# Block transposes on VectorE for the q, k and output tiles, and the elu's rounding moved to ScalarE, in an attention and feed-forward kernel

**Trace summary.** The page is one execution under the profiler, slowest core; times in us unless marked ns, Lnnn a source line. Parts: engine busy times, 40 slices in busy tenths (PEclk is TensorE's granted clock), DMA queues, the critical chain, the costliest instruction groups (busy, mean ns, idle before and its releaser), DMA issues.

```text
span 709.1 us, 9708 instructions
## 1 busy us (share of the span) xinstructions
PE 695.4 (98%) x3451; PEld 613.9 (87%) x3451; DVE 521.7 (74%) x833; ACT 475.2 (67%) x659; POOL 69.7 (10%) x105
## 2 busy tenths in 40 slices
PE   7999999999999999999999999999999999999997
PEld 5665799888899999999999999999999989999996
DVE  4898999998998888789775978788877774442000
ACT  6999699899877487888877548888876632331000
POOL 4432100001110000001010000001101000000000
PEclk9999999999999999999999999999999999999999
DMA  6356377898688675566566375558574446566542
GB/s 145 78 149 163 125 239 261 258 293 270 214 248 256 212 226 194 172 224 191 179 170 209 112 231 198 159 165 263 166 217 136 170 154 221 211 233 251 209 177 79
DMA packets 120543, 138.79 MB, mean 196 GB/s; under 512 B 70840, under 2 KB 96272, under 8 KB 114352
## 3 DMA queue, kind: packets, MB, share of 16 engines
q1 hardware_dynamic: 116304, 130.93, 57.4%
q0 software_dynamic: 3264, 7.02, 3.4%
q10 hardware_dynamic: 928, 0.23, 0.1%
HBM read 107.39 MB, written 30.76 MB: 195 GB/s over the span
## 4 chain that ended last, share of the span: by engine, by line
PE 84%; DVE 11%; issue 2%; ACT 2%; DMA 1%; SPq 0%; POOL 0%; DVEq 0%; POOLq 0%; ACTq 0%
PE acc_ps L450 19%; PE acc_ps L449 19%; PE acc_ps L451 19%; PE o_ps L401 4%; PE s_ps L380 4%; PE s_ps L386 4%; PE o_ps L422 3%; PE o_ps L426 3%; DVE w_pair L884 2%; PE t_ps L364 2%; DVE prob_lo L765 2%; PE acc_ps L533 2%; DVE e_sb L865 1%; DVE q_los L746 1%; PE den_ps L440 1%
## 5 line engine op out<-in xcount | busy, mean ns | idle before, releaser
L449 PE MATMUL acc_ps<-g_hi,w_pair 128*128 128x448 f32 x384 | 141.0, 367 | 0.0
L450 PE MATMUL acc_ps<-g_lo,w_pair 128*128 128x448 f32 x384 | 140.8, 367 | 0.0
L451 PE MATMUL acc_ps<-g_hi,w_pair 128*128 128x448 f32 x384 | 140.7, 366 | 0.0
L449 PE MATMUL acc_ps<-x_hi,w_pair 128*128 128x448 f32 x379 | 139.7, 369 | 1.0 <-DVE e_sb L865 1.0
L451 PE MATMUL acc_ps<-x_hi,w_pair 128*128 128x448 f32 x379 | 138.8, 366 | 0.0
L450 PE MATMUL acc_ps<-x_lo,w_pair 128*128 128x448 f32 x379 | 138.8, 366 | 0.0
L625 ACT ACTIVATE prob<-s_ps,tanh_scale 112x896 f32<-112x896 f32 x78 | 78.2, 1002 | 20.4 <-PE s_ps L386 20.3
L628 ACT ACTIVATE prob<-prob,cap_sb 112x896 f32<-112x896 f32 x84 | 87.8, 1046 | 2.7
L674 ACT ACTIVATE e_sb<-acc_ps 128x448 f32<-128x448 f32 x64 | 34.6, 541 | 78.9 <-PE acc_ps L451 66.1
L765 DVE TENSOR_TENSOR prob_lo<-prob,prob_hi 112x896 fp32r<-112x896 f32 x72 | 78.1, 1084 | 1.9 <-ACT prob_hi L636 1.6
L449 PEld LDWEIGHTS acc_ps<-x_hi,w_pair 128*128 128x128 f32 x379 | 71.2, 188 | 8.6 <-DVE w_pair L884 1.3
(11 more groups left out here) (90 smaller groups left out, 1088.0 us busy)
## 6 DMA issues: line engine op xcount, KB each, us to landing
w_pair<-w_split SPq DMA_DIRECT2D x48, 768.0 KB, 4.9
w_pair<-w_split SPq DMA_DIRECT2D x36, 1024.0 KB, 5.0
w_split<-w_pair SPq DMA_DIRECT2D x16, 768.0 KB, 5.2
w_split<-w_pair SPq DMA_DIRECT2D x12, 1024.0 KB, 7.8
w_raw<-in_moe_w_in SPq DMA_DIRECT2D x16, 384.0 KB, 3.9
w_raw<-in_moe_w_out SPq DMA_DIRECT2D x12, 512.0 KB, 5.8
qk_nat<-in_q SPq DMA_DIRECT2D x48, 112.0 KB, 3.1
v_nat<-in_v SPq DMA_DIRECT2D x48, 112.0 KB, 3.1
```

Source lines behind the costliest of these rows:

```text
L449: nc.tensor.matmul(acc[:, 0:S], wh, rows_hi(a), start=first and a == 0, stop=False)
L450: nc.tensor.matmul(acc[:, 0:S], wh, rows_lo(a), start=False, stop=False)
L451: last = nc.tensor.matmul(acc[:, 0:S], wl, rows_hi(a), start=False, stop=final and a == blocks[-1])
```

**Starting point.**

| what | value |
|---|---|
| median of the timed runs | 713.03 us |
| the profiled execution's own time | 710.93 us |
| span of the profiled execution | 709.1 us |
| PE, PEld, DVE, ACT, POOL busy | 98%, 87%, 74%, 67%, 10% |
| granted TensorE clock over the span | 0.999 |
| chain that ended last: PE, DVE, ACT, DMA | 84%, 11%, 2%, 1% |
| DMA packets; of them under 512 B | 120543; 70840 |
| queue 1 (SyncE's loads and fetches), share of 16 DMA engines | 57.4% |
| DVE: low part of q, two 64x448 passes a head (L746) | 618 ns each |
| DVE: high part of the elu (L868), 64 passes | 394 ns each, 25.2 us |
| DVE: copy of a turned output tile (L878), 24 passes | 689 ns each, 16.5 us |
| ACT: high part of q (L611, L613), one or two 64x448 passes a head | 526 to 528 ns each |
| ACT: exp of the elu (L676), 64 passes of 128x448 | 578 ns each |
| ACT: copy of an output tile (L683), 24 passes | 531 ns each |

**Task.**

```python
scores = np.matmul(q, k.transpose(0, 1, 3, 2)) / np.sqrt(64)
scores = cap * np.tanh(scores / cap)
attn = np.exp(scores - scores.max(-1, keepdims=True))
attn = attn / (attn.sum(-1, keepdims=True) + 1e-09)
x = np.matmul(attn, v).transpose(0, 2, 1, 3).reshape(4 * 448, 768)
h = x @ moe_w_in
g = np.where(h > 0.0, h, np.exp(np.minimum(h, 0.0)) - 1.0)
out = g @ moe_w_out
```

**Modification.** VectorE transposes 32x32 blocks within a 128-partition tile. For q, k and the output tiles the change has the DMA gather rows in 14 interleaved groups (pieces of 32 floats for q and the output), so that one VectorE instruction per tile makes the turned tile; the TensorE transposes, ScalarE's output copy, GpSimd's doubling of q and one of VectorE's two q passes go. q is loaded twice over, into both halves of the partitions; k of two heads is turned at once. The elu's high part is formed on ScalarE and its low part on VectorE, each placed one task later in its engine's order. Stores of batches 0 to 2 move from GpSimd's queue to SyncE's.

```diff
-    q_t = q.rearrange("b h (p c) d -> b h p c d", c=NT)
-    k_t = k.rearrange("b h (p c) d -> b h p c d", c=NT)
-    v_t = v.rearrange("b h (p c) d -> b h p c d", c=NT)
+    q_t = q.rearrange("b h (i t) (a j) -> b h a i t j", t=BLOCKS, j=BLK)
+    k_t = k.rearrange("b h (i t) d -> b h i (t d)", t=BLOCKS)
+    v_t = v.rearrange("b h (c p) d -> b h p c d", c=NT)
-    out_t = out.rearrange("(b p c) m -> b p c m", b=B, c=NT)
+    out_t = out.rearrange("(b i t) (c r j) -> b r i t c j", b=B, t=BLOCKS, r=QUADS, j=BLK)
...
+        def q_quad(eng, n, r, loaded):
+            return eng.dma_start(q_nat[n % 2][r * BLK:(r + 1) * BLK, :, :],
+                                 q_t[n // H, n % H, r % 2]).then_inc(loaded, 16)
+        def k_quad(eng, n, r):
+            at = BLK * (1 - r % 2)
+            return eng.dma_start(k_nat[r * BLK:(r + 1) * BLK, at:at + BLOCKS * D],
+                                 k_t[n // H, n % H]).then_inc(k_loaded, 16)
+        def store_batch(eng, m, r):
+            return eng.dma_start(out_t[m, r].rearrange("i t c j -> i (t c) j"),
+                                 y_rows[r * BLK:(r + 1) * BLK, :, :, :].rearrange("i t c j -> i (t c) j"))
...
# SyncE, for every head of batches 1 to 3 (loads three heads ahead)
-                        load_qk(n + 3)
+                        load_q(n + 3)
+                        load_k(n + 3)
...
+                    if b > 1 and 1 <= s <= QUADS:
+                        sp.wait_ge(y_rows_ready, (b - 1) * CO)
+                        store_batch(sp, b - 2, s - 1).then_inc(out_stored, 16)
...
# TensorE
-                    if H < n < TOTAL - 1:
-                        transpose_qk(n + 1)
-                    elif item[0] == "yt":
-                        turn(b - 1, item[1])
...
# ScalarE
-                nc.scalar.copy(k_stack[i][D:P, :], turned[D:P, 0:S]).then_inc(k_hi_ready, 1)
-                last = nc.scalar.copy(q_his[i][0:D, :], turned[0:D, 0:S])
-                if n >= H:
-                    last = nc.scalar.copy(q_his[i][D:P, :], turned[0:D, 0:S])
+                nc.scalar.copy(k_stack[i][mine, :], k_cols_of(n)[mine, 0:S]).then_inc(k_hi_ready, 1)
+                act.wait_ge(q_turned, n + 1)
+                nc.scalar.copy(q_his[i][:, :], q_cols(n)[:, 0:S]).then_inc(q_hi_ready, 1)
...
-            def copy_y(m, c):
-                nc.scalar.copy(y_cols[c % 2][:, :], acc_ps[c % 2][:, 0:S]).then_inc(y_copied, 1)
+            def round_hidden(b, items):
+                for item in items:
+                    if item[0] == "h":
+                        act.wait_ge(g_sum_ready, (b - 1) * KF + item[1] + 1)
+                        nc.scalar.copy(g_hi[:, item[1], :], e_sb[item[1] % 2][:, :]).then_inc(g_hi_ready, 1)
...
                     round_prob(2 * n)
+                    round_hidden(b, plan[s][0])
                     gap(b, plan[s][1])
                     soft_exp(2 * n + 1)
+                    round_hidden(b, plan[s][1])
                     round_prob(2 * n + 1)
...
# VectorE
+            def turn_q(n):
+                nc.vector.transpose(q_cols(n)[:, 0:S].rearrange("p (t i) -> p t i", i=BLK), q_nat[n % 2][:, :, :]).then_inc(q_turned, 1)
+            def turn_k(p):
+                rows = k_nat[:, BLK:BLK + BLOCKS * D].rearrange("p (t e) -> p t e", e=D)[:, :, 0:BLK]
+                keys = k_cols_of(2 * p)[:, 0:S].rearrange("p (c e t) -> p t c e", c=NT, t=BLOCKS)
+                nc.vector.transpose(keys, rows).then_inc(k_turned, 1)
...
-                for rows in (slice(0, D), slice(D, P)):
-                    last = nc.vector.tensor_sub(q_los[i][rows, :], turned[0:D, 0:S],
-                                                q_his[i][0:D, :].bitcast(F32))
-                last.then_inc(q_lo_ready, 1)
+                nc.vector.tensor_sub(q_los[i][:, :], q_cols(n)[:, 0:S], q_his[i][:, :].bitcast(F32)).then_inc(q_lo_ready, 1)
+                if 0 < n < TOTAL - 1:
+                    turn_q(n + 1)
+                    if n % 2 == 1:
+                        turn_k((n + 1) // 2)
...
-                nc.vector.tensor_copy(g_hi[:, t, :], e[:, :]).then_inc(g_hi_ready, 1)
-                dve.wait_ge(g_hi_ready, a + 1)
-                nc.vector.tensor_sub(g_lo[:, t, :], e[:, :], g_hi[:, t, :].bitcast(F32)).then_inc(g_ready, 1)
+            def low_hidden(b, items):
+                for item in items:
+                    if item[0] == "h":
+                        t = item[1]
+                        dve.wait_ge(g_hi_ready, (b - 1) * KF + t + 1)
+                        nc.vector.tensor_sub(g_lo[:, t, :], e_sb[t % 2][:, :], g_hi[:, t, :].bitcast(F32)).then_inc(g_ready, 1)
-            def copy_rows(m, c):
-                dve.wait_ge(y_turned, m * CO + c + 1)
-                nc.vector.tensor_copy(y_rows[:, :, c * P:(c + 1) * P],
-                                      acc_ps[c % 2][0:T, :].rearrange("p (t c) -> p t c", t=NT)).then_inc(y_rows_ready, 1)
+            def turn_rows(m, c):
+                dve.wait_ge(chunk_done, m * CHUNKS + KF + 2 * c + 2)
+                nc.vector.transpose(y_rows[:, :, c, :],
+                                    acc_ps[c % 2][:, 0:S].rearrange("p (t i) -> p t i", i=BLK)).then_inc(y_rows_ready, 1)
```

More of the change, by code:

```diff
@@ L46 @@
 GAPS = (
-    [[[("yt", -1), ("h", 0)], [("h", 1)], [("h", 2)]]]
+    [[[("h", 0)], [("h", 1)], [("h", 2)]]]
     + [[[("h", t)], [("h", t + 1)], [("h", t + 2)]] for t in (3, 6, 9, 12)]
@@ L57 @@
 LAST_GAPS = GAPS[:-1] + [[quarters(18, 1), quarters(19, 1), quarters(20, 4) + [("yt", CO - 1)]]]
+BLK = 32
+BLOCKS = S // BLK
+QUADS = P // BLK
 COMPACT = 4
@@ L111, in attention_feed_forward @@
         ident = sb("ident", [P, P])
-        qk_nat = [sb(f"qk_nat{i}", [T, NT, 2, D]) for i in range(2)]
+        q_nat = [sb(f"q_nat{i}", [P, BLOCKS, BLK]) for i in range(2)]
+        k_nat = sb("k_nat", [P, BLK + BLOCKS * D])
+        k_cols = sb("k_cols", [P, S])
         v_nat = [sb(f"v_nat{i}", [T, NT, P]) for i in range(2)]
@@ L141, in attention_feed_forward @@
         g_lo = sb("g_lo", [P, KF, S], F32R)
-        y_cols = [sb(f"y_cols{i}", [P, S]) for i in range(2)]
-        y_rows = sb("y_rows", [T, NT, DM])
+        y_rows = sb("y_rows", [P, BLOCKS, CO, BLK])
         t_ps = pb("t_ps", [P, 512])
@@ L158, in attention_feed_forward @@
         ident_ready = sem("ident_ready")
-        qk_loaded = [sem(f"qk_loaded{i}") for i in range(2)]
+        q_loaded = [sem(f"q_loaded{i}") for i in range(2)]
+        q_first_loaded = [sem(f"q_first_loaded{i}") for i in range(2)]
+        k_loaded = sem("k_loaded")
         v_loaded = [sem(f"v_loaded{i}") for i in range(2)]
-        qk_transposed = sem("qk_transposed")
+        q_turned = sem("q_turned")
+        k_turned = sem("k_turned")
         k_hi_ready = sem("k_hi_ready")
@@ L165, in attention_feed_forward @@
         q_lo_ready = sem("q_lo_ready")
-        q_doubled = sem("q_doubled")
         scores_ready = sem("scores_ready")
@@ L203, in attention_feed_forward @@
         g_hi_ready = sem("g_hi_ready")
-        y_copied = sem("y_copied")
-        y_turned = sem("y_turned")
         y_rows_ready = sem("y_rows_ready")
@@ L217, in prob_of, with q_cols, k_cols_of, k_rows @@
         def prob_of(s, u, feed):
-            return prob[u] if feed or s % 2 == 0 else y_rows[:, 2 * u:2 * u + 2, 0:S]
+            if feed or s % 2 == 0:
+                return prob[u]
+            flat = y_rows[:, :, :, :].rearrange("p t c j -> p (t c j)")
+            return flat[0:T, 2 * u * S:2 * (u + 1) * S].rearrange("p (j s) -> p j s", j=2)
         def scores_of(m):
             return acc_both if m < FIRST and m % 2 else s_ps
-        def turned_of(n):
-            return den_ps if n < H and n % 2 else t_ps
+        def q_cols(n):
+            return o_ps[0] if n == 1 else t_ps
+        def k_cols_of(n):
+            return den_ps if n < H else k_cols
+        def k_rows(n):
+            return (slice(0, D), slice(D, P)) if n % 2 == 0 else (slice(D, P), slice(0, D))
+        def q_quad(eng, n, r, loaded):
[5 more added lines that the diff above has]
+                                 k_t[n // H, n % H]).then_inc(k_loaded, 16)
         def recips_before(p):
@@ L245, in v_cols, with store_tile @@
             return slice(0, D) if i == 0 else slice(D, P)
+        def store_batch(eng, m, r):
+            return eng.dma_start(out_t[m, r].rearrange("i t c j -> i (t c) j"),
+                                 y_rows[r * BLK:(r + 1) * BLK, :, :, :].rearrange("i t c j -> i (t c) j"))
+        def store_tile(eng, m, c, r):
+            return eng.dma_start(out_t[m, r, :, :, c], y_rows[r * BLK:(r + 1) * BLK, :, c, :])
         def w_cols(w):
@@ L261, in _, with load_q, load_k @@
         def _(sp):
[L262 to L267, removed]
+            def load_q(n):
+                wait(sp, q_turned, n - 1)
+                for r in range(QUADS):
+                    q_quad(sp, n, r, q_loaded[n % 2])
+            def load_k(n):
+                if n % 2 == 0:
+                    wait(sp, k_turned, n // 2)
```

(136 more changed lines are left out.)

**Estimate beforehand.** TensorE was taken to bound the kernel from about 180 us, with engines and DMA sharing the limit from 100 to 180. Transposes -22, ScalarE +5 and late data +4 gave -13 us: 700 us, within 687 to 721.

**Outcome.** Run time went up by 8.0%.

The kernel after takes 769.82 us (median of 4 runs, 768.03 to 770.83) against 712.96 us before (4 runs beside them): a ratio of 1.0803, 95% interval 1.0787 to 1.0819. It is 8% slower; 700 us was forecast. The profiled execution's span went from 709.1 to 767.3 us, by 58.2 us.

What follows compares the result with a forecast made beforehand.

Steps and rivals of the forecast that it cites:

- 4 us of late data: Charge for DMA loads landing late, as q and output pieces raise its share to about 0.9 mid-kernel, past 1 near 160 us.
- The gain of the transposes: Transposes taken from TensorE where it is the limit: 13 us for about 34 heads, 9 us for 24 output tiles.
- The price of 0.39 us for four transposes: A head's four TensorE transposes: 0.31 us of held stream, estimated 0.39 with the slower start of the product after.
- The count of 34 heads: About 34 heads lie where TensorE is the limit, so removing their transposes gives 13 us.
- The price of a piece: DMA time per small piece, about 40 ns, from at most 1.3 us for 28 pieces an engine.
- The prediction's rival: Small pieces delay weights queued behind them, 5 us transfers becoming over 12; 0.8 us stall over 36 heads: 725 us; slower: 0.21.
- 5 us for the elu's rounding: Second batch's hidden stage, where ScalarE also rounds weights: 1.2 us more a head costs some 5 us over five heads.

**Why the prediction was wrong.**

**The main cause.** The change left SyncE no lead for k. The second half of each pair's k was issued at the start of the very task in which VectorE turns it, behind four loads of q (4.6 us in the longest wait). SyncE itself came to that issue late: in the second batch's tasks it was held until VectorE's last weight step of the task before, in the first attention until PE's products had freed the buffer of v. The turn of k waited 71.8 us for its load; PE stood behind it, and its clock fell to the lower level. With the second half issued one task earlier, beside the first, and nothing else changed, the kernel took 705.1 us instead of 769.8: 64.7 us from when two loads are issued.

**The step that failed** is the charge of "4 us of late data" for the DMA. The prediction priced the loads by pieces and share, as if each were still issued as far ahead of its use as before. It says nothing of the lead. The new lines `load_q(n + 3)` and `load_k(n + 3)` look like the old `load_qk(n + 3)`, but the use has moved: head `n + 3` of k was used two tasks later before, and is used in the same task after. In place of the 4 us the runs showed 71.8 us of waits at the turn of k and 64.7 us of time. The profile before could not show the wait, only the conditions for it: loads and weights in one queue in program order, and SyncE held by VectorE's weight steps in the second batch.

**Where the loss stopped.** Up to the first weight fetch from `w_split`, near the end of the second batch's tasks, 76.4 us were lost: 28.0 in the first attention and 48.4 in the second batch's tasks. With the second half of k issued earlier 22.0 and 41.2 us of these came back. Later, SyncE's weight steps are released by PE's finished chunks rather than by VectorE, and SyncE runs ahead: in the kernel after, k issued from 445.0 us was turned at 450.4 us, with no wait. From the first weight fetch on the kernel after is 18.2 us shorter than before.

**The gain of the transposes** was forecast at 22 us and measured as 18.2 us where PE is the limit, net of all else that changed there. The price of 0.39 us for four transposes agrees: in the kernel before the transposes of 23 heads and 24 output tiles lie behind the first fetch, an estimate of 18 us. The count of 34 heads was too high: only 27 heads were turned after 180 us, from where the prediction took TensorE to be the limit.

**The price of a piece** was too high. Of about 40 ns a piece, the run with k still late and q loaded in 1792-byte pieces (750.8 us; its scores are of other data) showed little: 78208 pieces fewer, and queue 1's packet time fell from 68.7% of 767.3 us on 16 engines to 65.4% of 749.3, that is by some 590 us of engine time, or 7.6 ns a piece at equal bytes. The prediction's rival, weights fetched too late behind small pieces, gave 725 us, nearer to the measured time, but by another way than the one that happened: PE's largest wait (37.2 us) was for VectorE, held by k. In the kernel after, PE is busy through 330 to 380 us with a DMA share of 0.88.

**ScalarE** was charged 5 us for the elu's rounding. That part alone, on the kernel before, cost 1.3 us of 712 (0.12%, interval 0.01 to 0.23%).

**What stays open.** With all of a pair's k issued early, the first weight fetch still comes 13.2 us later than before (242.2 against 229.0). About 2.5 us are the later first scores (9.7 against 7.2 us), and 6.0 us in all are lost by the end of the first hidden chunks; the other 7 us fall in the second batch's tasks, where the DMA share is 0.87 against 0.79. Which of the loads, or what else, costs them stays open.

**What to carry to other kernels.**

When a change moves a load or a use, count the steps between the issue and the use again, for each half of each buffer, and follow what holds the issuing engine: a load that waits for the engine which then needs it has no lead at all. A busy share cannot show this, for nothing is busy; here the sign was that all engines and the DMA fell together. The Trainium skill, "Trainium Kernel Development and Optimization", under Best Practices, advises two buffers to overlap DMA with compute; here the time of issue decided, since k kept its one buffer and 64.7 us came back; a second buffer for k was not tried.

**What the runs showed of the hardware.**

- VectorE's block transpose of 128x448 float32 took 660 ns into PSUM for q and 653 ns into PSUM for k, but 948 ns for k with the same strided order of columns into SBUF (the first batch's k goes to PSUM, later ones to SBUF):

```profile
L770 DVE STREAM_TRANSPOSE t_ps<-q_nat 128x448 f32<-128x448 f32 x47 | 31.0, 660 | 6.5 <-DMA q_nat<-in_q 1.3 <-DVE q_los L788 0.5
...
L778 DVE STREAM_TRANSPOSE k_cols<-k_nat 128x448 f32<-128x448 f32 x18 | 17.1, 948 | 54.3 <-DMA k_nat<-in_k 54.3
...
L778 DVE STREAM_TRANSPOSE den_ps<-k_nat 128x448 f32<-128x448 f32 x6 | 3.9, 653 | 17.4 <-DMA k_nat<-in_k 17.4
```

- Issuing a load holds SyncE for a time that depends on the pieces and on the moment: 427 ns (median) for 56 KB of q in 32 pieces, 622 ns in 448 pieces, and up to 2.5 us for one such load in the kernel after. Six issues a head for q and k held SyncE 5.4 to 6.9 us at three places near 200 us in the second batch's tasks; in the kernel before two issues held it 1.8 to 2.7 us, from 173 to 229 us.
